# A fused attention and mixture-of-experts kernel: half of the packing transfers move from SyncE's queue to GpSimd's, and two helpers are reordered

### What does this kernel compute?

```python
mag = np.sqrt(a_re * a_re + a_im * a_im)
scale = np.minimum(mag, 0.999) / (mag + 1e-06)
a_re_n, a_im_n = (a_re * scale, a_im * scale)
for t in range(S):
    new_re = ar * S_re - ai * S_im
    new_im = ar * S_im + ai * S_re
    kv = np.einsum('bhd,bhe->bhde', k[:, :, t], v[:, :, t])
    S_re, S_im = (new_re + kv, new_im)
    y[:, :, t] = np.einsum('bhd,bhde->bhe', q[:, :, t], S_re)
```

### What was edited?

Of the four products' transfers, those of the sine products (a = 1 and 3, 11 transfers a half) are issued from GpSimd's queue in place of SyncE's (and, for a = 3 of the very first half, of ScalarE's), with a semaphore of their own. GpSimd's `magnitude` now also waits for the carried angles of the chunk before, its `log_steps` for both halves' tangents; the transfers stand between the two in its queue. ScalarE squares the next chunk's decays before the sines of the current one, which moves them to another step.

```diff
-        PACKS = 16 * 22
+        PACKS, SINES = 16 * 11, 16 * 11
...
             def load_qk(n, g):
                 cols = slice(g * HALF, (g + 1) * HALF)
                 if n >= 1:
-                    sp.wait_ge(ev(f"packed{g}"), PACKS * n)
+                    sp.wait_ge(ev(f"sines_packed{g}"), SINES * n)
...
-                for a in range(2 if n == 0 and g == 0 else 4):
+                for a in ((0,) if n == 0 and g == 0 else (0, 2)):
...
             def magnitude(n, g):
                 pool.wait_ge(ev("squared"), 2 * (2 * (n - 1) + g + 1))
+                pool.wait_ge(ev("carried"), 2 * (n - 1) + g + 1)
                 pool.tensor_tensor(half(mg, g), half(mg, g), half(t1, g), ALU.add).then_inc(ev("mag2"), 1)
 
             def log_steps(n, g):
 
+                pool.wait_ge(ev("tangent"), 2 * n + 2)
                 pool.wait_ge(ev("halved"), 2 * n + g + 1)
                 pool.wait_ge(ev("corrections"), 2 * n + g + 1)
                 pool.tensor_tensor(half(t2, g), half(t2, g), half(t1, g), ALU.subtract).then_inc(ev("log_steps"), 1)
 
-            for n in range(1, NC):
-                for g in range(2):
-                    magnitude(n, g)
-                for g in range(2):
-                    log_steps(n, g)
+            def pack_sines(n, g, a):
+
+                if n >= 2:
+                    pool.wait_ge(ev("rows_ready"), B * (n - 1))
+                pool.wait_ge(ev("products"), 4 * (2 * n + g) + a + 1)
+                for dst, src in blocks_of(n, g, a):
+                    pool.dma_start(dst, src).then_inc(ev(f"sines_packed{g}"), 16)
+
+            for n in range(NC):
+                if n + 1 < NC:
+                    for g in range(2):
+                        magnitude(n + 1, g)
+                for g in range(2):
+                    for a in (1, 3):
+                        pack_sines(n, g, a)
+                if n + 1 < NC:
+                    for g in range(2):
+                        log_steps(n + 1, g)
...
             def chunk_waves(n):
 
                 yield from angles(n)
+                yield from squares(n + 1) if n + 1 < NC else (None, None)
                 yield from waves(n)
                 yield from decays(n)
                 if n + 1 < NC:
-                    yield from squares(n + 1)
                     yield from log_res(n + 1)
...
-            for a in range(2, 4):
-                act.wait_ge(ev("products"), a + 1)
-                for dst, src in blocks_of(0, 0, a):
-                    act.dma_start(dst, src).then_inc(ev("packed0"), 16)
+            act.wait_ge(ev("products"), 3)
+            for dst, src in blocks_of(0, 0, 2):
+                act.dma_start(dst, src).then_inc(ev("packed0"), 16)
...
-                first, second, third, fourth = ((2, 0, 0, 0), (0, 3, 5, 0), (0, 2, 2, 4), (0, 2, 4, 0))[s % B]
+                first, second, third, fourth = ((2, 0, 0, 0), (2, 3, 5, 0), (0, 2, 2, 2), (0, 2, 4, 0))[s % B]
...
                 pe.wait_ge(ev(f"packed{b // 2}"), PACKS * (c + 1))
+                pe.wait_ge(ev(f"sines_packed{b // 2}"), SINES * (c + 1))
```

### What does the profiler show before the change?

How to read it: one execution, slowest core, us unless ns; L and a number is a source line. 1 busy time by engine, 2 the same in 40 slices (tenths; PEclk the granted TensorE clock), 3 DMA queues, 4 the chain that set the end, 5 groups by cost and what they waited for, 6 DMA issues and landing times.

```text
span 968.2 us, 15122 instructions
## 1 busy us (share of the span) xinstructions
PE 771.7 (80%) x5546; PEld 575.5 (59%) x5546; DVE 477.2 (49%) x1172; ACT 316.8 (33%) x586; POOL 147.5 (15%) x149
## 2 busy tenths in 40 slices
PE   0068777787967416999999999999991999999995
PEld 0057777776957313656566656566650777777773
DVE  5989899899872473737474656552003000000000
ACT  9669595859531000111112121212210222222221
POOL 1112222222400001020201111113622011000000
PEclk9997797979887655999999999999995999999998
DMA  7175757575643030313131413243116988888870
GB/s 258 41 187 142 194 153 186 155 201 141 183 107 83 25 131 26 131 50 131 51 131 50 155 51 130 92 153 123 70 41 234 358 293 318 309 308 298 302 277 10
DMA packets 107672, 151.94 MB, mean 157 GB/s; under 512 B 21845, under 2 KB 86481, under 8 KB 106848
## 3 DMA queue, kind: packets, MB, share of 16 engines
q1 hardware_dynamic: 84368, 126.53, 40.9%
q0 software_dynamic: 5760, 14.58, 4.4%
q10 hardware_dynamic: 17488, 10.08, 3.5%
HBM read 115.92 MB, written 19.53 MB: 140 GB/s over the span
## 4 chain that ended last, share of the span: by engine, by line
PE 59%; DVE 14%; SPq 9%; issue 6%; DMA 5%; ACT 3%; ACTq 2%; POOL 1%; DVEq 0%; POOLq 0%
PE bank L851 14%; PE bank L864 13%; PE bank L990 9%; SPq L244 8%; PE bank L980 8%; PE bank L804 4%; PE bank L738 4%; DVE arena L1079 3%; DMA arena<-arena 3%; DVE arena L1110 2%; PE bank L888 1%; DMA arena<-sorted 1%; PE bank L840 1%; ACTq L673 1%; PE bank L877 1%
## 5 line engine op out<-in xcount | busy, mean ns | idle before, releaser
L851 PE MATMUL bank<-arena 128*128 128x384 f32 x384 | 141.0, 508 | 4.1 <-issue 3.5
L864 PE MATMUL bank<-arena 128*128 128x384 f32 x384 | 143.8, 505 | 0.0
L738 PE MATMUL bank<-arena 96*128 96x224 f32 (+1 forms) x384 | 101.7, 437 | 28.7 <-DMA arena<-arena 26.4
L738 PEld LDWEIGHTS bank<-arena 96*128 96x128 f32 x384 | 90.0, 255 | 34.5 <-DMA arena<-arena 27.6
L980 PEld LDWEIGHTS bank<-arena 128*128 128x128 f32 x864 | 102.1, 194 | 13.3 <-ACT arena L668 7.8
L980 PE MATMUL bank<-arena 128*128 128x128 f32 x864 | 105.8, 280 | 5.0 <-ACT arena L668 4.3
L990 PE MATMUL bank<-arena 128*128 128x384 f32 x288 | 98.9, 487 | 0.0
L851 PEld LDWEIGHTS bank<-arena 128*128 128x128 f32 x384 | 69.0, 193 | 41.5 <-issue 6.0
L864 PEld LDWEIGHTS bank<-arena 128*128 128x128 f32 x384 | 67.9, 192 | 32.2
L1459 DVE SCALAR_TENSOR_TENSOR arena<-bank,arena 128x384 f32<-128x384 f32 x18 | 11.1, 618 | 131.8 <-PE bank L990 131.8
L607 ACT ACTIVATE arena<-bank 128x384 f32<-128x384 f32 x64 | 31.4, 490 | 121.9 <-PE bank L851 121.9
(11 more groups left out here) (234 smaller groups left out, 1158.3 us busy)
## 6 DMA issues: line engine op xcount, KB each, us to landing
arena<-in_moe_w SPq DMA_DIRECT2D x52, 1536.0 KB, 7.3
arena<-arena SPq DMA_DIRECT2D x92, 144.0 KB, 2.7
arena<-in_v SPq DMA_DIRECT2D x6, 1024.0 KB, 7.5
arena<-in_a_re SPq DMA_DIRECT2D x12, 384.0 KB, 3.9
arena<-in_a_im SPq DMA_DIRECT2D x12, 384.0 KB, 4.8
arena<-in_q SPq DMA_DIRECT2D x12, 384.0 KB, 4.6
arena<-in_k SPq DMA_DIRECT2D x12, 384.0 KB, 5.4
rows<-x_rows ACTq DMA_DIRECT2D x24, 192.0 KB, 3.3
```

The lines of the kernel that those rows point to most:

```text
L738: mm = pe.matmul(bank[i][:, to:to + width], keys[p][0:SD, j * KW + e * P:j * KW + (e + 1) * P], queries[p][0:SD, from_:from_ + width], sta ...
L851: mm = pe.matmul(pP[f % 2][:, 0:CAP], w1_sb[p][:, kt * FF + f * P:kt * FF + (f + 1) * P], xeT[p][:, kt * CAP:(kt + 1) * CAP], start=(kt == ...
L864: mm = pe.matmul((pY, pKV)[m % 2][:, 0:DM], hT[p][:, f * CAP + t * P:f * CAP + (t + 1) * P], w2_sb[p][:, f * DM:(f + 1) * DM], start=(f == ...
```

### What were the times without the change?

| what | before |
|---|---|
| median of 3 runs | 965.61 us (962.06 to 971.23) |
| the profiled execution | 970.0 us, its span 968.2 us |
| busy share of the span: PE, DVE, ACT, POOL | 80%, 49%, 33%, 15% |
| SPq L244 (SyncE issuing the packing) in the chain that ended last, whole span | 8% |
| PE L738 (scores): idle before it, ended by DMA arena<-arena | 26.4 us |
| packing transfers of 144 KB (SPq): median from issue to landing | 2.7 us |
| TensorE clock granted from 54 to 246 us | 0.81 to 0.82 |

### Did it help?

Run time went down by 3.8%.

The changed kernel takes 930.06 us (median of 10 runs, 928.26 to 937.53) against 966.97 us for the kernel before in the same comparison: a ratio of 0.962, 95% interval 0.959 to 0.966, so 37 us faster. The profiled execution has a span of 931.0 us against 968.2.

What follows compares the result with a forecast made beforehand. VectorE's work and late packing from SyncE's queue together hold the 48 us chunk; 12 us over four chunks, about 6 in the last and perhaps 2 at the start make about 20 us: 946 us, range 926 to 984.

Steps and rivals of the forecast that it cites:

- the gain forecast for the repeating chunks: First 300 us: 45 us a chunk in place of 48, 12 us over four chunks.
- GpSimd's transfers cost 1.0 us each, about 11 us a half: GpSimd's queue: 22 sine transfers a chunk at its gather's price, 22 us, beside 10 us of sums.
- 3 had been forecast: Packing in a chunk: half 0 packed about 3 us sooner, half 1 some 10 us sooner.
- VectorE falls to about 40 us and waits less, 45 us in place of 48: Repeating chunk: less contention with GpSimd's sums and earlier packing cut VectorE's 43.1 busy us and its waits.
- The first sums lie partly beside scans, I take back 1.5 us: VectorE beside GpSimd's sums: contention of 1.6 us (first sums) and 3.2 (second), less 1.5 us still lost.
- The last chunk gains 6 us, the start 2: Last chunk's exposed packing: about 6 us gained; first chunk's start: perhaps 2.
- The way to the other side: GpSimd's queue fills at 1.5 us a transfer, late log steps hold sines: about 985 us; slower by over 1%: 0.23.

### Why was the prediction right on the direction and too small on the size?

The forecast was 946 us, 20 us faster; measured are 930 us, 37 us faster. The direction and the places were right; the gain forecast for the repeating chunks was half of what came, that for the last chunk (6 us) somewhat under two thirds, and that for the start held.

**The main cause.** A repeating chunk was held by two things that take each other's place: VectorE's own time, 43.3 us of which 4.8 were lost beside GpSimd's sums, and 4.2 us of waits for TensorE, whose inputs SyncE's queue had packed late. The change takes 3.3 us of the first and all of the second, and that chunk falls from 48.15 to 40.65 us, with no wait of VectorE left; the four repeating chunks gave 24.5 us together, the last chunk 9.7 and the start 2.3. Neither part does this alone. With the transfers put back on SyncE's queue and all else kept, the kernel took 970.1 us, as before: VectorE's busy time was down to 39.9 us, and its waits up from 4.2 to 8.3. With only the transfers moved it took 951.4 us and the repeating chunk 48.0: the waits were down to 2.2 us and the busy time up to 45.0; what that kernel won lay in the last chunk (10 us) and the start (3.5).

**"GpSimd's transfers cost 1.0 us each, about 11 us a half": too high, nearly twice what came.** It was taken from GpSimd's gathers of 128 rows (1.045 us), the nearest row at hand. The plain transfers took 0.54 us by their median (0.51 to 0.78), 6.07 us for the eleven of a half. TensorE could begin a chunk 5.1 us sooner after the chunk's first product, where 3 had been forecast, and the second half's packing no longer held its scores. The effect of the price was mis-sized too. In the kernel after, issuing starts 3.6 us behind the copy ahead of the first product and a transfer lands 3.5 us after its issue; with 11 us between them that makes 18 us, an estimate, against 19.7 before: 1.6 us sooner and not 3. At the price that came, the transfers for which TensorE still waits 3 us in a repeating chunk are SyncE's own.

**"VectorE falls to about 40 us and waits less, 45 us in place of 48": half right, and the term that made the sum too small.** The 40 us came (40.0). The other 5 us of the forecast chunk did not: with the packing early, VectorE waited for nothing, and 0.7 us of gaps were left. The sum counted 3 us a chunk and 6.1 were gained on average. With the idle times before them shorter, most scores also ran at the upper level of the clock (granted clock 0.96 in the chunk, 0.82 before).

**"The first sums lie partly beside scans, I take back 1.5 us": the size held, the place did not.** The second magnitude does fall beside the level scans, but there GpSimd waits (5.28 us for one sum) and the scans don't. The 1.6 us that remained are lost to the second log sum, beside the first phase operation of a half (2.17 us in place of 0.55). What the placing of the sums is worth was not in the forecast by itself: with the two new waits of GpSimd's sums left out, the kernel took 953.9 us (ratio to before 0.985, with them 0.962: about 22 us), mostly because one tangent operation a chunk then stood behind two sums (4.90 us in place of 0.96). The Trainium skill, "SBUF — State Buffer", section "Who interferes with whom", says that a VectorE instruction with two inputs in SBUF (the on-chip memory) contends with a GpSimd instruction that reads it, and that whoever issues first holds the ports for the whole instruction. The traces agree that one side waits for the other, in both directions: 4.90 us on VectorE's side, 5.28 on GpSimd's. On who issued first they do not bear the rule out: by the recorded starts the one that waited began first both times (the tangent at 189.34 us and the sums at 189.85; the sum at 153.40 and the scans at 153.67), and no run shows the order of issue itself.

**"The last chunk gains 6 us, the start 2": 9.7 and 2.3.** Nothing is prepared beside the last chunk's matmuls, so its 30 us of issuing from one queue was exposed; shared between two queues it cost 9.7 us less. Moving the transfers alone gave the same 10 us there, and putting them back alone took them away (57.2 us in place of 47.6, 57.4 before).

**The way to the other side was real, by another path.** The prediction said that at 1.5 us a transfer or more the log steps would come late, hold ScalarE's squares and sines and bring about 985 us, 51 us a chunk. With every sine transfer cut in two, 12.7 to 13.3 us of issuing a half, the kernel took 976.0 us, slower than before (ratio 1.007, interval 1.0045 to 1.009), and its chunk 48.5 us. ScalarE did wait 3.0 us a chunk for log steps, but VectorE waited only for scores, 5.2 us: late packing did it, not the held sines. That is not far above the 11 us a half on which the forecast of 946 rested, so its model took the effect of the issue price for milder than it is. No run was made at 11 us; between 6 us (930) and 13 us (976) it would lie somewhere near 960, an estimate on a straight line, which is hardly faster than before (967). So the forecast's own price did not carry its 20 us; that it pointed the right way is owed to a price half as high, and that is luck.

What stays open: no run was made with both sums placed and the squares in their old place. With the sums unplaced, the early squares made no difference that is clear of the noise (953.9 us with them, 951.4 without): the repeating chunk was 2.2 us shorter and the start 4.8 us longer.

### What carries over to other kernels?

When an in-order engine is 90% busy and its few waits are for something that another queue delivers late, count both together: saving only its busy time turns into waits, and saving only the waits can turn into contention; test each part alone before crediting it. Price a transfer's issue on a queue from a row of the same kind, since 6 or 13 us of issuing a half decided here between 37 us faster and 8 us slower. Where GpSimd must compute beside a full VectorE, place its instructions by a wait behind the last of a run of VectorE operations that read two inputs from SBUF, and let them run beside operations that read PSUM (the matmuls' result banks): two masks took 1.27 us beside a sum as without one. An operation with a single SBUF input is not safe either: the scaling that came next took 2.17 us in place of 0.55.

### What did the runs show of the hardware?

- Issuing a plain on-chip transfer costs GpSimd 0.51 to 0.64 us in the kernel after from 120 us on, hardly more for 144 KB (0.63) than for 16 KB (0.52), with VectorE busy all the while; SyncE's queue took 0.61 us by its median in the kernel before, and 0.69 from one to the next (39 in 26.8 us).
- Beside VectorE's products (two inputs, 0.95 us for 768 columns) these issues keep their price. Beside its pair of halving operations (one input, 0.55 us for as many columns) one side gave way: with doubled transfers one issue took 1.40 us, in three chunks, and the pair its usual 1.02; in the chunks of the kernel after from 120 us on the pair took 1.19 and the issues their usual time. The rows of the first case:

```profile
146.39 1.40 POOL L344 DMA_DIRECT2D arena<-arena  x1
146.63 1.02 DVE L1080 TENSOR_SCALAR arena<-arena 128x768 f32<-128x768 f32 x2
```

- The Trainium skill, "SBUF — State Buffer", section "SBUF: two separate sides", warns that GpSimd cannot write the descriptors of its transfers while VectorE runs an operation in a 2-port performance mode. The traces agree so far as that the issue of 1.40 us stands beside the faster operations of one input; since only two of them a chunk stand there, it cost 0.85 us.
- Two GpSimd sums in a row can hold one VectorE instruction for both (4.90 us for a 0.96 us operation, 5.93 for one of 0.95), and even a copy of six columns waited (1.67 us in place of 0.17).
- Two scans over the chunk's columns kept their 1.7 us each while a GpSimd sum recorded as started 0.27 us before them took 5.28 us and ended 1.6 us after the second: the sum gave way to both. Elsewhere it was the scan that gave way (3.25 us in place of 1.76, beside a sum that began 0.34 us before it).
